# GpSimd's low parts wait for VectorE's last quotient too; v's low part in one piece, a slot sooner; block 1's third h ahead of block 0's last y

## The chip, the cores and the metric

One core of a Trainium2 chip. The time is the device time of one execution, in microseconds. The cores' engines are TensorE (PE, matmuls; PEld is its weight load), VectorE (DVE), ScalarE (ACT), GpSimd (POOL) and SyncE (SP, which issues DMAs). Each works through its own list of instructions in order and waits for the others on semaphores.

## What is computed

```python
def _attn_ref(q, k, v, tau):              # q, k, v: 1 x 6016 x 256
    qn = q / (np.linalg.norm(q, axis=1, keepdims=True) + 1e-06)
    kn = k / (np.linalg.norm(k, axis=1, keepdims=True) + 1e-06)
    s = kn.transpose(0, 2, 1) @ qn / tau
    ...softmax over the last axis gives a...
    return v @ a
def _moe_ref(x, w_in, w_out, a, b):       # w_in 256 x 2048
    h = x @ w_in
    P = a[0] + a[1] * h + a[2] * h2 + a[3] * h3
    Q = 1.0 + np.abs(b[0]) * np.abs(h) + np.abs(b[1]) * h2
    return (P / (Q + 1e-06)) @ w_out
def _moe2_ref(x, w_gate, w_val, w_out):   # w_gate, w_val 256 x 1536
    gate = 1.0 / (1.0 + np.exp(-(x @ w_gate)))
    return gate * (x @ w_val) @ w_out
```

## The kernel before

**Stages.** The first 57 us or so load q and k, form the 256 x 256 scores and their softmax, and fold them with w_in into one matrix m (256 x 2048), so that h = v m. Then 16 blocks of 376 tokens follow. A block has 8 pairs of h tiles (a pair is 2 x 128 of the 2048 hidden columns, a tile of 128 x 752), and 12 tiles of the gated second stage, which run one to two blocks behind. Each block is a `step` of 8 slots (j = 0 to 7), and every engine has a `step` of its own that walks through the same `slots`; blocks 0 and 1 and the last two are written out, the others are a loop.

**High and low parts.** Matmuls in the fast format lose bits, so most operands are split: the high part is a copy in the fast format (ScalarE), the low part what is left, x - hi (VectorE or GpSimd). A product is then three matmuls, hi·hi, hi·lo, lo·hi (`product3`, L906 to L908; `add_y`, L1021 to L1023). GpSimd makes the low parts of the weights (`weights_lo` L404 and, for w2's rows, `weights_lo_rows` L412, one or more pieces a slot as `LATE_LO` lists them), of block 1's v (L419) and, from block 1 on, of each pair's g (L456).

**Block 0.** The numbers of pairs run on: block 0 has pairs 0 to 7, block 1 pairs 8 to 15. In slot j of block 0 TensorE does the h of pair j + 1 (`hidden`) and then the product of pair j - 2 with w1 into y (`add_raw_y`, L1035: 8 unsplit matmuls). `hidden` waits for `horner2` (h of an earlier pair read out of its PSUM bank), `add_raw_y` for `g_ready`. ScalarE turns h into a first polynomial term and |h| (L584, L586; then `h_read` rises), makes `vb` (L593), and a reciprocal as Ln and Exp (`first_seed`, L568, L570). VectorE in `first_slot`: two Horner steps on h, read from PSUM (L813, L815; then `horner2`), a split of m in early slots (L689, PSUM), the quad term (L778, `first_quad`, both inputs in SBUF), then for the pair before the two steps of `first_seeded` (L784, L787, SBUF; `scaled` rises at the second) and last the quotient (L794, `first_quotient`; `g_ready` rises). GpSimd's pieces wait for `h_read` of the slot.

**The seam.** In slot 7 of block 0 TensorE does the first h of block 1 (pair 8), and does it in two halves by c: v's low part is also made in halves by GpSimd, c = 0 at the end of slot 6 (`v_half_ready`) and c = 1 at the start of slot 7 (`v_lo_ready`); `spare_products` (small matmuls on constants, whose result nobody reads) stand between the halves. In block 1 slot 0 has the h of pair 9 and the raw product of pair 6, slot 1 the raw product of pair 7 and then the h of pair 10, slot 2 the h of pair 11 and then the first gate tile. VectorE's slots of block 1 do the same work as L841, L845 (reciprocal's steps), L859, L865 (Horner, PSUM), L878 (quad, SBUF). ScalarE's order in slots 1 and 2 of block 1 is: high part of y (L557), Ln and Exp of pair 9, the table load for the sigmoid (L620), the sigmoid of the first gate (L546), the read of pair 10's h (L627, L630), high part of g (L637). Then come GpSimd's w2 rows, its low part of g (L456) and TensorE's first `add_y` (L1021), ahead of which 6 more spare products stand (`Y_SPARES`). ScalarE's split of v for block 1 (L480) waits for block 0's last h, and SyncE loads the next v once `v_lo_ready` has risen. No order is planned by a program; it is all written by hand.

Of the kernel before, what the change touches and what calls it, by code (L numbers as in the profile page):

```python
# [17 lines left out]
P = 128  # L18


def attention_rational_gated_kernel(nc, q, k, v, tau, w_in, w_out1, coef_a, coef_b, w_gate, w_val, w_out2, out):
# [3 lines left out]
    ALU = mybir.AluOpType  # L25
# [6 lines left out]
    CC = C // P  # L32
# [57 lines left out]
    EARLY, POOL_HI, COEF_AFTER = 6, 6, 6  # L90
    COEF_SPREAD_BEFORE = 9
    LOG_PAIRS, RING = PAIRS + 2, (4, PAIRS + 4)
    FIRST_SPARES, SEAM_SPARES, Y_SPARES = 5, 14, 6
    NORMS_AT, TURN_AT = NT - 14, NT - 2

    with ExitStack() as ctx:
# [3 lines left out]
        def sem(name):  # L100
            return ctx.enter_context(nc.semaphore(name))
# [107 lines left out]
        w_loaded = [sem(f"w_loaded{n}") for n in range(9)]  # L209
        w_hi_ready, w_lo_ready, pool_hi_ready = sem("w_hi_ready"), sem("w_lo_ready"), sem("pool_hi_ready")  # L210
        v_loaded, v_hi_ready, v_lo_ready = sem("v_loaded"), sem("v_hi_ready"), sem("v_lo_ready")
        v_half_ready = sem("v_half_ready")
        h_done, h_read, vb_ready = sem("h_done"), sem("h_read"), sem("vb_ready")
        h_half, h_half_read, half_horner1 = sem("h_half"), sem("h_half_read"), sem("half_horner1")
        o_half, o_half_ready = sem("o_half"), sem("o_half_ready")
# [30 lines left out]
        for n in reversed(range(T2 // 4)):  # L246
            chunks.append((w2_v[:, 4 * n:4 * n + 4, :], w2_hi[:, 4 * n:4 * n + 4, :], w2_lo[:, 4 * n:4 * n + 4, :]))
        W2_AT = len(chunks) - T2 // 4
        LATE_LO = {1: ((6, 0, 4),), 2: ((7, 0, 4),), 3: ((8, 0, 4),), 4: ((9, 0, 4),), 5: ((10, 0, 3),),
                   6: ((10, 3, 4),), 7: ((11, 0, 1),), 8: ((11, 1, 4),), 9: ((12, 0, 3),), 10: ((12, 3, 4),)}  # L250
        assert len(chunks) == 13 and W2_AT == 10 and POOL_HI == EARLY and T2 == 12

        def staged(n):
# [7 lines left out]
        def as_f32(ap):  # L261
            return ap.bitcast(F32)
# [7 lines left out]
        def is_block(i, n):  # L270

            return isinstance(i, int) and i == n
# [110 lines left out]
        @block.gpsimd  # L383
        def _(pool):

            nc.gpsimd.memset(consts[:, 0:1], SEED_BIAS).then_inc(o_stored, 16)
            nc.gpsimd.memset(consts[:, 1:2], -RIPPLE_D)
            nc.gpsimd.memset(consts[:, 2:3], 0.0).then_inc(g_hi_ready, PAIRS)
            nc.gpsimd.memset(consts[:, 3:4], 0.0).then_inc(g_lo_ready, PAIRS)
            nc.gpsimd.memset(norm_guard, 1e-6).then_inc(newton1, LOG_PAIRS)  # L390
            nc.gpsimd.memset(sum_guard, 1e-9).then_inc(e2_ready, LOG_PAIRS)
            nc.gpsimd.memset(q_one, Q_ONE)
            nc.gpsimd.memset(ones[:], 1.0).then_inc(consts_ready, 1)
            nc.gpsimd.memset(ident[:], 0.0).then_inc(ident0, 1)
            pool.wait_ge(ident0, 1)
            nc.gpsimd.affine_select(out=ident[:], in_=ident[:], compare_op=ALU.not_equal, fill=1.0, base=0,
                                    pattern=[[-1, P]], channel_multiplier=1).then_inc(ident_ready, 1)

            def weights_lo(n):
                if n == POOL_HI:  # L400
                    pool.wait_ge(pool_hi_ready, 1)
                else:
                    pool.wait_ge(w_hi_ready, n + 1 if n < POOL_HI else n)
                nc.gpsimd.tensor_tensor(chunks[n][2], staged(n), as_f32(chunks[n][1]),  # L404
                                        ALU.subtract).then_inc(w_lo_ready, 1)

            def weights_lo_rows(n, lo, hi):

                pool.wait_ge(w_hi_ready, n)
                pool.wait_ge(m_done, len(M_TILES) if n == len(chunks) - 1 else M_LOW)  # L410
                pool.wait_ge(w_lo_ready, n)
                part = nc.gpsimd.tensor_tensor(chunks[n][2][:, lo:hi, :], staged(n)[:, lo:hi, :],  # L412
                                               as_f32(chunks[n][1][:, lo:hi, :]), ALU.subtract)
                if hi == 4 or (n, hi) == (len(chunks) - 1, 3):
                    part.then_inc(w_lo_ready, 1)

            def v_lo_half(c):
                pool.wait_ge(v_hi_ready, 2)
                half = nc.gpsimd.tensor_tensor(v_lo[:, c, :], v_in[:, c, :], as_f32(v_hi[:, c, :]), ALU.subtract)  # L419
                if c == 1:  # L420
                    half.then_inc(v_lo_ready, 1)
                else:
                    half.then_inc(v_half_ready, 1)

            def pool_hi():

                pool.wait_ge(w_loaded[STAGE_OF[POOL_HI]], 16)
                pool.wait_ge(quad_ready, 1)
                nc.gpsimd.tensor_copy(chunks[POOL_HI][1], staged(POOL_HI)).then_inc(pool_hi_ready, 1)

            pool.wait_ge(v_lo_ready, 1)
            for n in range(W1_CHUNKS):
                weights_lo(n)
            pool.wait_ge(kq_multiplied, NT)
            for n in range(W1_CHUNKS, EARLY):
                weights_lo(n)
            pool_hi()

            def step(i, first, carry, head, tail):
                for j, now, late, old, gone, early, second, left in slots(i, first, carry, head, tail):  # L440
                    if is_block(i, 0) and j > 0 or is_block(i, 1) and j < 3:
                        pool.wait_ge(h_read, now + 1)
                        if is_block(i, 0) and j == PAIRS - 1:
                            v_lo_half(1)
                        for n_w, lo, hi in LATE_LO[now]:
                            if n_w < W2_AT:
                                weights_lo(n_w)
                            else:
                                weights_lo_rows(n_w, lo, hi)
                        if is_block(i, 0) and j == PAIRS - 2:  # L450
                            v_lo_half(0)
                    if old is not None and not unsplit(old):
                        n = j % 2
                        pool.wait_ge(g_hi_ready, old + 1)
                        wait_count(pool, y_added, old + (-1))
                        nc.gpsimd.tensor_tensor(g_lo[n], g[n], as_f32(g_hi[n]),  # L456
                                                ALU.subtract).then_inc(g_lo_ready, 1)

            steps(pool, step)


# [440 lines left out]
        def _(pe):  # L902
# [30 lines left out]
            def spare_products(count, dst=ps_spare):  # L933
                for _ in range(count):
                    nc.tensor.matmul(dst, ones[:], ones[:], start=True, stop=True)
# [50 lines left out]
            first_hidden(1, 0)  # L986
            first_hidden(1, 1).then_inc(h_done, 1)

            def hidden(i, j, pair, cc=(0, 1)):

                h = hidden_of(i, j)
                if j == 0:
                    pe.wait_ge(v_half_ready if cc == (0,) else v_lo_ready, 1 if cc == (0,) else i + 1)
                if is_block(i, 0) and j == RING[0]:
                    pe.wait_ge(m_lo_ready, M_SPLITS.index(9) + 1)
                elif isinstance(pair, int) and RING[0] < pair < RING[1]:
                    pe.wait_ge(horner2, pair - 1)
                elif not is_block(i, 0) or j > 2:
                    pe.wait_ge(horner2, pair)
                elif j == 2:  # L1000
                    pe.wait_ge(horner2, 1)
                for x in range(2):
                    f = slice((2 * j + x) * P, (2 * j + x + 1) * P)
                    if is_block(i, 0):
                        pe.wait_ge(m_lo_ready, m_splits_for(f.start, f.stop))
                    last = product3(h[:, x, :], [((m_hi[:, c, f], m_lo[:, c, f]), (v_hi[:, c, :], v_lo[:, c, :]))
                                                    for c in cc], begins=(cc[0] == 0), ends=(cc[-1] == 1))
                if cc[-1] == 1:
                    last.then_inc(h_done, 1)

            def add_y(j, pair, block_count):

# [59 lines left out]
            def first_pair(j, old):  # L1072
                if 0 < j < RING[0]:
                    hidden(0, j, j)
                for n_m in M_AT[j] if j < len(M_AT) else ():
                    m_tile(n_m)
                if RING[0] - 1 <= j < PAIRS - 1:
                    hidden(0, j + 1, j + 1)
                elif j == PAIRS - 1:
                    hidden(1, 0, PAIRS, cc=(0,))  # L1080
                    spare_products(SEAM_SPARES, ps_gate[:, 0:P])
                    hidden(1, 0, PAIRS, cc=(1,))
                if old is not None:
                    add_raw_y(old)

            def second_pair(j, old):
                if j == 0:
                    hidden(1, 1, PAIRS + 1)
                if j < 2:
                    add_raw_y(old)  # L1090
                if j == 1:
                    hidden(1, 2, PAIRS + 2)
                elif j == 2:
                    hidden(1, 3, PAIRS + 3)
                elif j == 3:
                    spare_products(Y_SPARES, ps[:, 0, 0:P])
# [59 lines left out]
```

## Time and profile before

| | us |
|---|---|
| median of 3 runs | 1209.54 |
| the three runs | 1207.74, 1209.54, 1209.75 |
| the profiled execution | 1208.97 |
| its span | 1207.0 |
| TensorE busy in the span | 1194.9 |
| VectorE busy | 1066.9 |
| ScalarE busy | 881.3 |
| GpSimd busy | 257.7 |

The span is what the profile covers, from the first to the last instruction; the rest of the profiled execution's time lies around it. All times in the rows are counted from the start of the span. Matmuls overlap each other, so the length of one (0.33 us) is more than the step from one to the next (0.17 us for 376 columns of the fast format). L12 is line 12 of the kernel; "idle before" in brackets is how long the engine had stood and who released it.

### The profile page before, as it was taken

What the parts mean: (1) busy time and instruction counts of PE and PEld (TensorE: products, weight loads), DVE (VectorE), ACT (ScalarE), POOL (GpSimd) and SP (SyncE); (2) the same over time, 40 slices, a digit from 0 to 9 for tenths busy, and PEclk for the clock granted to TensorE, in tenths of its full rate; (3) what the DMA queues carried; (4) which work ended last, traced back from release to release, by engine and by line L of the source; (5) the groups of instructions that cost most, each with busy time, mean ns of one, the idle gap of its engine ahead of it and who ended that gap; (6) DMA issues with size and microseconds to landing.
All of it is one profiled execution on the core that took longest, in us unless ns stands there. A gap on an engine that the chain in (4) does not pass through costs nothing.

```text
span 1207.0 us, 19578 instructions
## 1 busy us (share of the span) xinstructions
PE 1194.9 (99%) x6794; PEld 1168.8 (97%) x6794; DVE 1066.9 (88%) x1369; ACT 881.3 (73%) x1267; POOL 257.7 (21%) x153
## 2 busy tenths in 40 slices
PE   9998999999999999999999999999999999999998
PEld 8876999999999999999999999999999999999998
DVE  7799999899999989999998999999899989989843
ACT  6897777677777867767786777778687777868632
POOL 0442221122122212212121121212122121212110
PEclk9999999999999999999999999999999999999999
DMA  9820000000000000000000000000000000000000
GB/s 367 299 65 13 1 14 14 13 5 7 13 13 13 13 13 13 0 13 13 13 13 13 13 0 13 13 13 13 13 13 0 13 13 13 13 0 13 0 14 14
DMA packets 15868, 33.83 MB, mean 28 GB/s; under 512 B 1383, under 2 KB 6247, under 8 KB 15847
## 3 DMA queue, kind: packets, MB, share of 16 engines
q1 hardware_dynamic: 14982, 32.51, 7.5%
q10 hardware_dynamic: 864, 1.05, 0.2%
q8 instruction: 12, 0.20, 0.1%
q14 instruction: 10, 0.07, 0.0%
HBM read 27.39 MB, written 6.16 MB: 28 GB/s over the span
## 4 chain that ended last, share of the span: by engine, by line
PE 90%; DVE 5%; DMA 1%; SPq 1%; issue 1%; ACT 1%; DVEq 0%; ACTq 0%
PE ps L908 17%; PE ps L906 17%; PE ps L907 17%; PE ps L1021 7%; PE ps L1022 7%; PE ps L1023 7%; PE ps L1060 5%; PE ps L1062 5%; PE ps L1061 5%; DMA kq<-in_q 1%; PE ps L920 1%; SPq L341 1%; DVE work L794 1%; PE ps L1035 1%; PE ps L943 1%
## 5 line engine op out<-in xcount | busy, mean ns | idle before, releaser
L456 POOL TENSOR_TENSOR g_parts<-work,g_parts 128x752 fp32r<-128x752 f32 x120 | 218.7, 1823 | 814.3 <-ACT g_parts L637 814.3
L627 ACT ACTIVATE work<-ps,neg_a 128x752 f32<-128x752 f32 x120 | 117.6, 980 | 143.8 <-PE ps L908 82.3
L906 PE MATMUL ps<-v_hi,m_hi 128*128 128x376 f32 x512 | 174.3, 340 | 0.4 <-DVE work L865 0.2
L908 PE MATMUL ps<-v_hi,m_lo 128*128 128x376 f32 x512 | 171.5, 335 | 0.0
L907 PE MATMUL ps<-v_lo,m_hi 128*128 128x376 f32 x512 | 170.4, 333 | 0.0
L1021 PE MATMUL ps<-g_parts,w_hi 128*128 128x376 f32 x480 | 160.7, 335 | 0.4 <-POOL g_parts L456 0.4
L1022 PE MATMUL ps<-g_parts,w_hi 128*128 128x376 f32 x480 | 160.0, 333 | 0.0
L1023 PE MATMUL ps<-g_parts,w_lo 128*128 128x376 f32 x480 | 159.4, 332 | 0.0
L751 DVE TENSOR_TENSOR work<-work,ps 128x376 f32<-128x376 f32 x192 | 104.0, 541 | 53.3 <-PE ps L908 40.4
L859 DVE TENSOR_TENSOR work<-work,ps 128x752 f32<-128x752 f32 x120 | 112.2, 935 | 38.0 <-ACT work L630 36.4
L663 ACT ACTIVATE work<-work,consts 128x752 f32<-128x752 int32 x118 | 108.4, 919 | 38.8 <-DVE work L878 38.8
L551 ACT ACTIVATE ys<-work 128x376 fp32r<-128x376 f32 x192 | 98.6, 514 | 44.8 <-PE ps L1062 44.7
L1060 PE MATMUL ps<-ys,w_hi 128*128 128x376 f32 x384 | 129.2, 336 | 0.2 <-DVE ys L773 0.2
L908 PE MATMUL ps<-ys,wv_lo 128*128 128x376 f32 x384 | 128.7, 335 | 0.0
L906 PE MATMUL ps<-ys,wg_hi 128*128 128x376 f32 x384 | 127.8, 333 | 0.8 <-DVE ys L768 0.8
L908 PE MATMUL ps<-ys,wg_lo 128*128 128x376 f32 x384 | 128.5, 335 | 0.0
L1062 PE MATMUL ps<-ys,w_lo 128*128 128x376 f32 x384 | 128.5, 335 | 0.0
L906 PE MATMUL ps<-ys,wv_hi 128*128 128x376 f32 x384 | 127.7, 332 | 0.5 <-DVE work L751 0.5
L907 PE MATMUL ps<-ys,wg_hi 128*128 128x376 f32 x384 | 127.9, 333 | 0.0
L1061 PE MATMUL ps<-ys,w_hi 128*128 128x376 f32 x384 | 127.9, 333 | 0.0
L907 PE MATMUL ps<-ys,wv_hi 128*128 128x376 f32 x384 | 127.9, 333 | 0.0
L562 ACT ACTIVATE work<-work,consts 128x752 f32<-128x752 f32 x118 | 108.9, 923 | 24.7 <-DVE work L841 24.7
(131 smaller groups left out, 2876.8 us busy)
## 6 DMA issues: line engine op xcount, KB each, us to landing
work<-in_v SPq DMA_DIRECT2D x16, 376.0 KB, 3.0
out<-work SPq DMA_DIRECT2D x15, 376.0 KB, 2.3
kq<-in_k SPq DMA_DIRECT2D x9, 512.0 KB, 13.2
kq<-in_q SPq DMA_DIRECT2D x9, 512.0 KB, 14.8
before<-in_moe_w_out SPq DMA_DIRECT2D x5, 512.0 KB, 12.6
before<-in_moe_w_in SPq DMA_DIRECT2D x8, 256.0 KB, 7.7
before<-in_moe_w_gate SPq DMA_DIRECT2D x2, 512.0 KB, 9.5
before<-in_moe_w_val SPq DMA_DIRECT2D x2, 512.0 KB, 6.7
```

The costliest lines, as they stand in the source:

```text
L456: nc.gpsimd.tensor_tensor(g_lo[n], g[n], as_f32(g_hi[n]), ALU.subtract).then_inc(g_lo_ready, 1)
L627: nc.scalar.activation(poly[n], h, ACT.Identity, scale=neg_a[:, 3:4], bias=neg_a[:, 2:3])
L859: nc.vector.tensor_tensor(poly[n], poly[n], hidden_of(i, j), ALU.mult).then_inc(horner1, 1)
L906: nc.tensor.matmul(dst, l_hi, r_hi, start=(begins and n == 0), stop=False)
L907: nc.tensor.matmul(dst, l_hi, r_lo, start=False, stop=False)
L908: last = nc.tensor.matmul(dst, l_lo, r_hi, start=False, stop=(ends and n == len(parts) - 1))
L1021: nc.tensor.matmul(acc_y[:, c, :], l_hi, r_hi, start=(j == 0 and x == 0), stop=False)
L1022: nc.tensor.matmul(acc_y[:, c, :], l_hi, r_lo, start=False, stop=False)
L1023: last = nc.tensor.matmul(acc_y[:, c, :], l_lo, r_hi, start=False, stop=(j == PAIRS - 1 and x == 1))
L1060: nc.tensor.matmul(acc_o[:, c, :], l_hi, s_hi[n], start=(m == 0), stop=False)
L1061: nc.tensor.matmul(acc_o[:, c, :], l_hi, s_lo[n], start=False, stop=False)
L1062: last = nc.tensor.matmul(acc_o[:, c, :], l_lo, s_hi[n], start=False, stop=(m == T2 - 1))
```

## The change

On GpSimd, the wait of a slot of block 0 (from slot 2) and of block 1's slot 0 is no longer for `h_read` alone but also for `g_ready` at the slot's number less one, which is the quotient that ends VectorE's slot before. In block 1's slot 1 the second wait is for `scaled` of pair 8. v's low part for block 1 is one instruction of 128 x 752 in slot 6 in place of two of 128 x 376 in slots 6 and 7; the w2 piece (10, 3, 4) moves from slot 6 to slot 7. On TensorE, pair 8's h is done in one go behind `v_lo_ready`; `SEAM_SPARES` goes from 14 to 3 and moves from between its halves to block 1's slot 1, behind the h of pair 10, which now stands ahead of the raw product of pair 7. The semaphore `v_half_ready` goes. The number of products and subtractions in the result is the same.

```diff
-    FIRST_SPARES, SEAM_SPARES, Y_SPARES = 5, 14, 6
+    FIRST_SPARES, SEAM_SPARES, Y_SPARES = 5, 3, 6
...
-                   6: ((10, 3, 4),), 7: ((11, 0, 1),), 8: ((11, 1, 4),), 9: ((12, 0, 3),), 10: ((12, 3, 4),)}
+                   6: (), 7: ((10, 3, 4), (11, 0, 1)), 8: ((11, 1, 4),), 9: ((12, 0, 3),), 10: ((12, 3, 4),)}
...
-            def v_lo_half(c):
+            def first_v_lo():
                 pool.wait_ge(v_hi_ready, 2)
-                half = nc.gpsimd.tensor_tensor(v_lo[:, c, :], v_in[:, c, :], as_f32(v_hi[:, c, :]), ALU.subtract)
-                if c == 1:
-                    half.then_inc(v_lo_ready, 1)
-                else:
-                    half.then_inc(v_half_ready, 1)
+                nc.gpsimd.tensor_tensor(v_lo[:], v_in, as_f32(v_hi[:]), ALU.subtract).then_inc(v_lo_ready, 1)
...
                     if is_block(i, 0) and j > 0 or is_block(i, 1) and j < 3:
                         pool.wait_ge(h_read, now + 1)
-                        if is_block(i, 0) and j == PAIRS - 1:
-                            v_lo_half(1)
+                        if is_block(i, 1) and j == 1:
+                            pool.wait_ge(scaled, now)
+                        elif is_block(i, 0) and j > 1 or is_block(i, 1) and j == 0:
+                            pool.wait_ge(g_ready, now - 1)
                         for n_w, lo, hi in LATE_LO[now]:
...
                         if is_block(i, 0) and j == PAIRS - 2:
-                            v_lo_half(0)
+                            first_v_lo()
...
-            def hidden(i, j, pair, cc=(0, 1)):
+            def hidden(i, j, pair):
...
-                    pe.wait_ge(v_half_ready if cc == (0,) else v_lo_ready, 1 if cc == (0,) else i + 1)
+                    pe.wait_ge(v_lo_ready, i + 1)
...
-                    hidden(1, 0, PAIRS, cc=(0,))
-                    spare_products(SEAM_SPARES, ps_gate[:, 0:P])
-                    hidden(1, 0, PAIRS, cc=(1,))
+                    hidden(1, 0, PAIRS)
...
                 if j == 0:
                     hidden(1, 1, PAIRS + 1)
+                if j == 1:
+                    hidden(1, 2, PAIRS + 2)
+                    spare_products(SEAM_SPARES, ps_gate[:, 0:P])
                 if j < 2:
                     add_raw_y(old)
-                if j == 1:
-                    hidden(1, 2, PAIRS + 2)
                 elif j == 2:
```

## Rows read from the trace of the kernel before

**Rows 1.** The page's list of engines: busy time, share of the span, instructions.

```profile
PE 1194.9 (99%) x6794; PEld 1168.8 (97%) x6794; DVE 1066.9 (88%) x1369; ACT 881.3 (73%) x1267; POOL 257.7 (21%) x153
```

**Rows 2.** Waits from 60 to 125 us: total, times, longest, in us.

```profile
PE ps L1035 <- DVE work L794: 4.6, 4, 2.8
```

**Rows 3.** Chain that ended last, 60 to 130 us: start, length, piece.

```profile
101.98 2.40 DVE work L794
...
109.98 4.49 PE ps L1035 x8
...
120.08 0.97 ACT work L627
```

**Rows 4.** VectorE by time: start and length in us, line, tiles, idle before.

```profile
81.59 0.93 DVE L778 TENSOR_TENSOR work<-work 128x752 f32<-128x752 f32 x1
...
84.39 0.94 DVE L794 SCALAR_TENSOR_TENSOR work<-work 128x752 f32<-128x752 f32 x1
...
89.95 1.27 DVE L794 SCALAR_TENSOR_TENSOR work<-work 128x752 f32<-128x752 f32 x1
...
95.83 1.53 DVE L794 SCALAR_TENSOR_TENSOR work<-work 128x752 f32<-128x752 f32 x1
...
101.98 2.40 DVE L794 SCALAR_TENSOR_TENSOR work<-work 128x752 f32<-128x752 f32 x1
...
109.84 0.93 DVE L841 SCALAR_TENSOR_TENSOR work<-work 128x752 f32<-128x752 f32 x1
...
113.48 0.93 DVE L878 TENSOR_TENSOR work<-work 128x752 f32<-128x752 f32 x1
...
118.99 0.94 DVE L794 SCALAR_TENSOR_TENSOR work<-work 128x752 f32<-128x752 f32 x1
...
120.74 0.55 DVE L751 TENSOR_TENSOR work<-work,ps 128x376 f32<-128x376 f32 x1 [0.80 <-PE ps L908]
...
123.66 1.47 DVE L878 TENSOR_TENSOR work<-work 128x752 f32<-128x752 f32 x1
```

**Rows 5.** GpSimd by time, the same columns.

```profile
78.96 2.69 POOL L404 TENSOR_TENSOR wv_lo<-before,wv_hi 128x1024 fp32r<-128x1024 f32 x1 [3.41 <-ACT work L586]
...
84.39 2.63 POOL L412 TENSOR_TENSOR w_lo<-before,w_hi 128x768 fp32r<-128x768 f32 x1 [2.75 <-ACT work L586]
...
95.36 1.21 POOL L419 TENSOR_TENSOR v_lo<-work,v_hi 128x376 fp32r<-128x376 f32 x1 [3.14 <-ACT work L586]
...
101.03 2.54 POOL L412 TENSOR_TENSOR w_lo<-work,w_hi 128x768 fp32r<-128x768 f32 x1 [3.07 <-ACT work L630]
...
110.73 2.63 POOL L412 TENSOR_TENSOR w_lo<-work,w_hi 128x768 fp32r<-128x768 f32 x1 [7.16 <-ACT work L630]
...
122.53 1.79 POOL L456 TENSOR_TENSOR g_parts<-work,g_parts 128x752 fp32r<-128x752 f32 x1
```

**Rows 6.** TensorE by time, the same columns.

```profile
94.93 3.29 PE L935 MATMUL ps<-ones 128*128 128x128 f32 x28
...
99.08 2.69 PE L1035 MATMUL ps<-work,before 128*128 128x376 f32 x8
...
121.49 0.33 PE L906 MATMUL ps<-ys,wv_hi 128*128 128x376 f32 x1
...
124.38 0.44 PE L1021 MATMUL ps<-g_parts,w_hi 128*128 128x376 f32 x1 [0.36 <-POOL g_parts L456]
```

**Rows 7.** Stretches: busy time of each engine, granted clock (PEclk), DMA share.

```profile
107.30:110.00 2.70, 0.02 (x1) 0.02 (x1) 2.59 (x4) 2.65 (x4) 0.00 (x0) 1.00 0.00 0
...
111.00:112.00 1.00, 1.00 (x3) 0.46 (x2) 1.00 (x2) 0.70 (x1) 1.00 (x1) 0.50 0.00 0
```

**Rows 8.** ScalarE by time, the columns of the timelines.

```profile
115.20 0.92 ACT L568 ACTIVATE work<-work,consts 128x752 f32<-128x752 f32 x1
...
117.00 1.28 ACT L620 ACT_TABLE_LOAD   x1
...
119.70 0.48 ACT L546 ACTIVATE work<-ps 128x376 f32<-128x376 f32 x1 [1.42 <-PE ps L908]
```

More of the change, by code:

```diff
@@ L211, in attention_rational_gated_kernel @@
         v_loaded, v_hi_ready, v_lo_ready = sem("v_loaded"), sem("v_hi_ready"), sem("v_lo_ready")
-        v_half_ready = sem("v_half_ready")
         h_done, h_read, vb_ready = sem("h_done"), sem("h_read"), sem("vb_ready")
@@ L1006, in hidden @@
                     last = product3(h[:, x, :], [((m_hi[:, c, f], m_lo[:, c, f]), (v_hi[:, c, :], v_lo[:, c, :]))
-                                                    for c in cc], begins=(cc[0] == 0), ends=(cc[-1] == 1))
-                if cc[-1] == 1:
-                    last.then_inc(h_done, 1)
+                                                    for c in range(CC)])
+                last.then_inc(h_done, 1)
             def add_y(j, pair, block_count):
```

## The prediction, made before the change was run

> **What bounds the kernel now.** Read three views in this order. First the page's list of engines: TensorE is busy 1194.9 of 1207.0 us, VectorE 1066.9 [rows 1]. From this the change, which touches only slots of block 0 and the start of block 1, can give back at most the 12.1 us in which TensorE stands still, plus any time in which it is busy at a low clock; everything after the seam runs at TensorE's rate, so an instant saved at the seam arrives unchanged at the end. Second, the waits in the seam's stretch: TensorE waits 4.6 us in 4 pieces for VectorE's L794, the longest 2.8 us [rows 2]; L794 is `first_quotient`, the last VectorE instruction of each slot of block 0. Third, the chain of waits: through this stretch it runs on VectorE, has a 2.40 us quotient at 101.98, leaves VectorE with quotient 7, enters TensorE at 109.98 with the raw product of pair 7, and comes out over ScalarE's L627 at 120.08 [rows 3]. The order of work, not TensorE, sets the time from about 81 to 124 us.
>
> Two things in this stretch are longer than they need be. (a) Quotients. A quotient with nothing beside it takes 0.94 us (84.39, 118.99); those of slots 5, 6 and 7 take 1.27, 1.53 and 2.40 [rows 4]. Each long one begins while a GpSimd subtraction runs: the GpSimd piece at 101.03 lasts to 103.57 [rows 5], and the quotient that began at 101.98 ends at 104.38, 0.81 us after it [rows 4]. So the VectorE instruction did not run slower, it stood until GpSimd let go and then ran. The converse shows too: the GpSimd piece that starts beside the quotient at 84.39 takes 2.63 us for 768 columns, where 752 columns take 1.79 us at 122.53 [rows 5]; it stood 0.8 us. Excluded are VectorE's instructions that read PSUM: those behind 110.73, beside a GpSimd piece, are not delayed (L878 starts on time at 113.48) [rows 4, 5]. L878 at 123.66, three SBUF operands, takes 1.47 us instead of 0.93 for the same reason [rows 4], so the lock hits L778/L878 as well as quotients. (b) The clock. TensorE does nothing from 107.30 to 110.00 and then has a granted clock of 0.50 (1.2 GHz) from 111.00 to 112.00 [rows 7]; the eight raw matmuls at 109.98 take 4.49 us [rows 3], the same eight at 99.08 take 2.69 [rows 6].
>
> **The change, part by part.** I follow VectorE up to quotient 7, then the path to the first y product of block 1 that TensorE does with split operands, L1021 at 124.38 [rows 6], from where the pattern repeats.
>
> Slot 4: GpSimd now waits for quotient 2; its piece was issued at 78.96 and lasted 2.69 us, to 81.65 [rows 5], being held by that quotient anyway. With a semaphore's passage on top (I take 0.1 to 0.15 us, what lies between the end of one engine's work and the start of the other's in these rows) it ends at about 81.8, and L778, due at 81.59 [rows 4], stands 0.2 us. **Loss 0.2.** Queued behind the waiting GpSimd instruction is only its next piece. Slots 2 and 3: `h_read` comes no earlier than the quotient there; nothing.
>
> Slot 5: the piece at 84.39 begins after quotient 3 instead of beside it, and ends some 0.1 later against L778. **Loss 0.1.** Quotient 4 (89.95) starts before any GpSimd work, since GpSimd now waits for it and has no weight piece in slot 6: 1.27 - 0.94 = **gain 0.33** [rows 4].
>
> Slot 6: v's low part, 752 columns in one, starts when `v_hi` and quotient 4 are done, 91.4 to 91.5, and takes the 1.8 us of an equal shape (122.53) [rows 5]: until 93.3. VectorE meanwhile runs its two PSUM instructions, and L778, due at about 93.0, stands. **Loss 0.25** (0 to 0.5, the latter if ScalarE is late with `v_hi`). Quotient 5 (95.83) is free: the half of v's low part at 95.36 [rows 5] is gone and the two 256-column pieces wait for this quotient: 1.53 - 0.94 = **gain 0.59**. The two pieces (some 1.6 us) lie beside the next slot's PSUM instructions, 1.87 us long.
>
> Slot 7: the 768-column piece, at 101.03 before [rows 5], waits for quotient 6: 2.40 - 0.94 = **gain 1.46** [rows 4]. It now lies beside L859 and L865 and ends about when L878 is due: **loss 0.1**. Who waits behind GpSimd: `w_lo_ready` for the gate, met at 112 against a gate that starts after 114.
>
> Sum for the end of quotient 7: -(0.33+0.59+1.46) + (0.2+0.1+0.25+0.1) = -1.7 us, so 108.2 instead of 109.9.
>
> TensorE's side. Of the 28 small products at 94.93 (3.29 us) [rows 6] six records remain, about 0.7 us, and elsewhere. The long ones stood before the raw product of pair 5, which was ready at 97.36 and started at 99.08; now it starts when quotient 5 ends, 97.0. TensorE has slack here: it waits for quotients 5 and 6, about 1.2 and 0.9 us. Pair 10's h (12 matmuls, 2.05 us at a step of 0.17; all of the page's matmuls give 1194.9 / 6794 = 0.176 [rows 1]) moves into the hole at 107 us before quotient 7; it needs pair 8's `horner2`, done by 104.5, and its bank is free by then. With it and the six spares the hole of 2.76 us shrinks to about 0.3 us, so I expect the clock to stay at 2.4 GHz and the raw product of pair 7 to take 2.7 us: 108.3 to 110.9. Behind it stands pair 11's h, now waiting for pair 9's `horner2`.
>
> Path behind quotient 7. From the start of L841 (109.84) to the end of L878 (113.48 + 0.93 = 114.41) VectorE has 4.57 us without a hole [rows 4]; now 0.1 more, because the 768-column piece at 110.73 [rows 5] is issued only behind L845. L841 starts at 108.15, so pair 9's quad ends at 112.8. ScalarE's Ln began at 115.20 because y's high part stood before it; the pair Ln and Exp takes 1.8 us, then the table load at 117.00 lasts 1.28, and the sigmoid began at 119.70 because the gate's product was late [rows 8]. Now y's high part (raw product done 110.9) comes at 111.8, so Ln starts at 112.9, the table is loaded at 116.0, and pair 11's h (from 112.0) lets the gate's product end at about 115.3. The sigmoid goes at 116.0: 3.7 before 119.70. From sigmoid to L1021 the two branches take what they took: 124.38 - 119.70 = 4.68 over ScalarE and GpSimd. The other one runs over quotient 9 and `times_value`: Ln and Exp end at 114.7, then three instructions in a row on VectorE, 2.9 us by the lengths of L841 and L794, 0.55 for the product with the value [rows 4], and on TensorE six matmuls (1.0) and the 12 small records of the spare products behind them (12 x 3.29 / 28 = 1.4 [rows 6]): 120.6 to 120.7. Both say L1021 starts at 120.7 instead of 124.38: **-3.7 us**. Of this 1.7 us are the freed quotients and the rest is the order: block 1's h in the hole and full clock behind it. What is late next is VectorE itself, then the table load.
>
> The Trainium skill bears on this in two places. SBUF — State Buffer, Who interferes with whom, states that VectorE and GpSimd hold a shared port pair as an exclusive lock for a whole instruction and that two SBUF inputs suffice; the 0.81 us after GpSimd's end agrees, and a sharing of bandwidth would have given back less than the 1.46. TensorE: Matmul & The Clock Gate, HAM oscillation, speaks against thinning the spare products: idle gaps between bursts put the clock back. That is the second rival below.
>
> **The sum.** The profiled execution took 1208.97 us (span 1207.0); 1208.97 - 3.7 = 1205.3. The median of the three runs is 1209.54, 0.57 above, which would give 1205.8; I write **1205.6**. Bounds: the unknown sizes are slot 6's loss (0 to 0.5), the other three overlaps (0.4 together, could be 0 to 1.0), and whether the quotients lose all of 2.38. That is 1 us either side: 1204.5 to 1206.8.
>
> **Rivals.** (1) *A new low clock in another place.* TensorE now has about 1.2, 0.9, 0.3 and 1.0 us idle between 95 and 112, where small products filled 3.3 us. For it: one hole of 2.7 us did cost the clock [rows 7]. Against: the other three waits there, 1.8 us together [rows 2], did not. If it falls before quotient 7 there is slack for part; if it falls across the raw product of pair 7 and pair 11's h it costs 4.49 - 2.69 = 1.8 us: 1207.4. (2) *The collisions move rather than go*: L778 and L878 stand for what the quotients no longer do. Then only the order's part is left, -2.0: 1207.5. Against: only 0.1 to 0.3 us of each piece overhangs the PSUM instructions. (3) *Nothing*: the path was not this one, or the hole is refilled by a later wait (the table load, which has 0.5 us to spare over the gate): 1209. (4) *Slower*: one mechanism, the low clock between 95 and 107. With fewer fillers TensorE at 1.2 GHz would take 4.5 for each raw product and twice 2.05 for each h, 8.6 us a slot where VectorE needs 89.95 - 84.39 = 5.6 [rows 4]; TensorE becomes the bound there and loses 3.0 us a slot, in two slots 6.0 against the gain of 3.7: 1211.3. It decides from 1.2 slots at low clock (3.7 / 3.0).
>
> **How the numbers follow.** Forecast 0.66, rival 1 0.11, rival 2 0.10, rival 3 0.08, rival 4 0.05. The range reaches from 1204.2 to 1207.8, taking in rivals 1 and 2. A measurement of this kernel can tell about 0.2% (2.4 us, so 1207.1) from no change: faster 0.68 (the forecast and a little of rivals 1 and 2), same 0.26, slower 0.06.
>
> **What would show it.** Quotients of slots 5, 6, 7 (L794's successor) at 0.94 us; one v low part of about 1.8 us; the raw product of pair 7 at 2.7 us with clock 1.00 throughout; the longest TensorE wait near 1.2 us; the first L1021-like product at about 120.7 us. Wrong if some `work<-work` VectorE instruction of 1.3 us or more appears in slots 4 to 7, if the granted clock is 0.50 anywhere, or if the ScalarE table load no longer ends by 116.

## The result

| | before | changed |
|---|---|---|
| median of 10 runs, us | 1209.33 | 1205.47 |
| lowest and highest, us | 1207.29, 1209.84 | 1204.70, 1205.78 |
| ratio, 95% interval | | 0.9972 [0.9962, 0.9981] |
| span of the profiled execution, us | 1207.0 | 1203.7 |

The time fell by 3.9 us, 0.28%. 1205.6 had been predicted. One thing in the table asks for an explanation: the ten runs of the kernel before lie in two groups, four from 1207.29 to 1207.92 and six from 1209.15 to 1209.84, with nothing between. Those of the changed kernel lie within 1.1 us, in one group.

The trace of the changed kernel starts slot 4 of block 0 (L810) at 80.01 us, that of before at 79.31; this 0.70 us comes from the load phase, which the change does not touch (it is there already at 50 us), and is taken off below wherever two traces are compared. It is scatter between executions: in the ten traces of this document slot 4 starts anywhere from 79.31 to 80.56 us. The line numbers are 1 to 4 lower: L791 is the quotient, L775 and L875 the quad terms, L1031 the raw product, L1017 the split y product.

**The page.** Answers [rows 1]: TensorE is busy 3.0 us less, VectorE 2.2 and GpSimd 3.9; nearly all of the last is time that GpSimd used to stand inside its own instructions.

```profile
PE 1191.9 (99%) x6772; PEld 1165.5 (97%) x6772; DVE 1064.7 (88%) x1369; ACT 881.3 (73%) x1267; POOL 253.8 (21%) x152
```

**VectorE by time.** Answers [rows 4]; columns are start, length (us), engine, line, operation, tiles. The quotients of slots 4 to 7 and of pair 7 all take 0.94, where three took 1.27, 1.53 and 2.40. The two quad terms that were to stand (wait inside the instruction), in slots 4 and 6, take 1.13 and 1.21. One collision is left as it was, behind the part that the change touches: the quad term at 120.36 takes 1.47, as the one at 123.66 did [rows 4], beside GpSimd's low part of g.

```profile
80.01 0.93 DVE L810 TENSOR_TENSOR work<-work,ps 128x752 f32<-128x752 f32 x1
...
82.28 1.13 DVE L775 TENSOR_TENSOR work<-work 128x752 f32<-128x752 f32 x1
...
85.29 0.94 DVE L791 SCALAR_TENSOR_TENSOR work<-work 128x752 f32<-128x752 f32 x1
...
88.03 0.96 DVE L775 TENSOR_TENSOR work<-work 128x752 f32<-128x752 f32 x1
...
90.87 0.94 DVE L791 SCALAR_TENSOR_TENSOR work<-work 128x752 f32<-128x752 f32 x1
...
93.61 1.21 DVE L775 TENSOR_TENSOR work<-work 128x752 f32<-128x752 f32 x1
...
96.70 0.94 DVE L791 SCALAR_TENSOR_TENSOR work<-work 128x752 f32<-128x752 f32 x1
...
102.25 0.94 DVE L791 SCALAR_TENSOR_TENSOR work<-work 128x752 f32<-128x752 f32 x1
...
104.99 0.96 DVE L875 TENSOR_TENSOR work<-work 128x752 f32<-128x752 f32 x1
...
107.83 0.94 DVE L791 SCALAR_TENSOR_TENSOR work<-work 128x752 f32<-128x752 f32 x1
...
112.33 0.94 DVE L875 TENSOR_TENSOR work<-work 128x752 f32<-128x752 f32 x1
...
120.36 1.47 DVE L875 TENSOR_TENSOR work<-work 128x752 f32<-128x752 f32 x1
```

**GpSimd by time.** Answers [rows 5]. The 768-column pieces take 1.83, 1.82 and 1.81 us instead of 2.63, 2.54 and 2.63: they no longer start beside a VectorE instruction with two SBUF inputs. v's low part is one instruction, let go by its high part (L477); for the weights' pieces the bracket now names L791, the quotient, and in block 1's slot 1 L842, the step that raises `scaled`.

```profile
80.23 2.39 POOL L403 TENSOR_TENSOR wv_lo<-before,wv_hi 128x1024 fp32r<-128x1024 f32 x1 [3.94 <-DVE work L791]
86.37 1.83 POOL L411 TENSOR_TENSOR w_lo<-before,w_hi 128x768 fp32r<-128x768 f32 x1 [3.75 <-DVE work L791]
92.22 1.80 POOL L418 TENSOR_TENSOR v_lo<-work,v_hi 128x752 fp32r<-128x752 f32 x1 [4.02 <-ACT v_hi L477]
...
103.33 1.82 POOL L411 TENSOR_TENSOR w_lo<-work,w_hi 128x768 fp32r<-128x768 f32 x1 [3.92 <-DVE work L791]
110.66 1.81 POOL L411 TENSOR_TENSOR w_lo<-work,w_hi 128x768 fp32r<-128x768 f32 x1 [5.51 <-DVE work L842]
```

**TensorE and ScalarE by time.** Answer [rows 6, 8]. Pair 10's h begins at 105.59, and the six small records behind it (107.93) end as quotient 7 is done, so the raw product of pair 7 starts at 108.82 without a wait and takes 2.79 us where it took 4.49 [rows 3]. The split y product starts at 121.09, which with the 0.70 taken off is 3.99 us sooner than 124.38. The table load ends as the sigmoid starts: 115.11 + 1.28 = 116.39.

```profile
97.69 2.79 PE L1031 MATMUL ps<-work,before 128*128 128x376 f32 x8 [0.98 <-DVE work L791]
...
103.25 2.79 PE L1031 MATMUL ps<-work,before 128*128 128x376 f32 x8 [0.69 <-DVE work L791]
105.59 0.62 PE L903 MATMUL ps<-v_hi,m_hi 128*128 128x376 f32 x1
...
107.93 0.83 PE L932 MATMUL ps<-ones 128*128 128x128 f32 x6
108.82 2.79 PE L1031 MATMUL ps<-work,before 128*128 128x376 f32 x8
112.46 0.44 PE L903 MATMUL ps<-v_hi,m_hi 128*128 128x376 f32 x1 [0.85 <-DVE work L862]
...
121.09 0.44 PE L1017 MATMUL ps<-g_parts,w_hi 128*128 128x376 f32 x1
```

```profile
113.31 0.92 ACT L565 ACTIVATE work<-work,consts 128x752 f32<-128x752 f32 x1 [0.86 <-DVE work L875]
...
115.11 1.28 ACT L617 ACT_TABLE_LOAD   x1
116.41 0.48 ACT L543 ACTIVATE work<-ps 128x376 f32<-128x376 f32 x1
```

**Stretches.** Answers [rows 7]; columns are the stretch, its length, busy time of PE, PEld, DVE, ACT, POOL, then the granted clock. It is 1.00 where it was 0.50.

```profile
109.00:112.00 3.00, 2.62 (x8) 1.26 (x8) 2.96 (x4) 1.84 (x3) 1.34 (x1) 1.00 0.00 0
```

### The profile page after: what moved, and what is told of

Its sections match the earlier page's. It is cut to its first block, busy times and chain, and to the rows that moved or that the text cites. A ratio compares the mean times of both kernels' runs of the same rounds, so it can differ in the third digit from the quotient of the medians.

```text
span 1203.7 us, 19532 instructions
## 1 busy us (share of the span) xinstructions
PE 1191.9 (99%) x6772; PEld 1165.5 (97%) x6772; DVE 1064.7 (88%) x1369; ACT 881.3 (73%) x1267; POOL 253.8 (21%) x152
## 4 chain that ended last, share of the span: by engine, by line
PE 90%; DVE 5%; DMA 2%; SPq 1%; issue 1%; ACT 1%; DVEq 0%; ACTq 0%
PE ps L905 17%; PE ps L903 17%; PE ps L904 17%; PE ps L1017 7%; PE ps L1018 7%; PE ps L1019 7%; PE ps L1056 5%; PE ps L1058 5%; PE ps L1057 5%; DMA kq<-in_q 2%; PE ps L917 1%; SPq L340 1%; SPq L342 1%; PE ps L940 1%; DVE work L875 0%
## 5 line engine op out<-in xcount | busy, mean ns | idle before, releaser
L1017 PE MATMUL ps<-g_parts,w_hi 128*128 128x376 f32 x480 | 160.7, 335 | 0.0
```

Source lines behind the costliest of these rows:

```text
L1017: nc.tensor.matmul(acc_y[:, c, :], l_hi, r_hi, start=(j == 0 and x == 0), stop=False)
```

## The experiments

Two causes can be switched one by one: whether GpSimd's pieces collide with the quotients, and whether TensorE has the 2.8 us hole ahead of the raw product of pair 7. All times are medians, beside runs of the kernel before on the same chip: 1209.19 us (29 runs, 1207.61 to 1211.22) for the first four, 1209.28 (28 runs, 1207.12 to 1210.50) for the last four. The line numbers move with each edit: the quotient is L787 in the runs without the waits, L798 in the one with the waits alone, L794 in those that change only TensorE, L791 or L793 in the others; the raw product is L1027, L1039, L1035 and L1031.

### The change without the waits

```diff
-                        if is_block(i, 1) and j == 1:
-                            pool.wait_ge(scaled, now)
-                        elif is_block(i, 0) and j > 1 or is_block(i, 1) and j == 0:
-                            pool.wait_ge(g_ready, now - 1)
```

> The changed kernel without its added waits of GpSimd (on the quotient, and on pair 8's scaled); the rest of the change stands. Theory (GpSimd and VectorE exclude each other, and quotients pay for it): the quotient of pair 6 is again about 2.4 us, that of pair 5 between 1.3 and 1.7 (two 256-column pieces begin beside it), that of pair 4 stays 0.94 since slot 6 has no weight piece any more; the slot 4 stand of 0.2 us in the quad term goes. Quotient 7 ends 1.8 us later than in the changed kernel, the first split y product too, and the time is 1207.0 to 1207.5, clock 1.00. Rival (the waits are worth nothing, only TensorE's order is): 1205.5, as the changed kernel.

Measured: 1207.57 us (11 runs, 1206.20 to 1208.55), ratio 0.9986 [0.9977, 0.9995]. VectorE by time:

```profile
96.89 1.27 DVE L787 SCALAR_TENSOR_TENSOR work<-work 128x752 f32<-128x752 f32 x1
...
102.77 2.37 DVE L787 SCALAR_TENSOR_TENSOR work<-work 128x752 f32<-128x752 f32 x1
```

GpSimd by time, and TensorE's raw product of pair 6:

```profile
96.50 0.87 POOL L411 TENSOR_TENSOR w_lo<-before,w_hi 128x256 fp32r<-128x256 f32 x1 [2.28 <-ACT work L579]
97.53 1.22 POOL L411 TENSOR_TENSOR w_lo<-work,w_hi 128x256 fp32r<-128x256 f32 x1 [0.17 <-POOL w_lo L411]
101.81 2.54 POOL L411 TENSOR_TENSOR w_lo<-work,w_hi 128x768 fp32r<-128x768 f32 x1 [3.06 <-ACT work L623]
```

```profile
105.19 2.79 PE L1027 MATMUL ps<-work,before 128*128 128x376 f32 x8 [2.14 <-DVE work L787]
```

The quotients of pairs 4, 5 and 6 are 0.94, 1.27 and 2.37, the second just under the 1.3 to 1.7 that was expected, and each long one can be added up: GpSimd's piece at 96.50 is over at 97.37, and 0.79 us later quotient 5 is done; the one at 101.81 is over at 104.35, and quotient 6 is done 0.79 later. The second small piece (97.53, 1.22 instead of 0.73) stood in its turn behind the quotient. By the medians the waits are worth 1207.57 - 1205.47 = 2.1 us. The expected range ended at 1207.5, and the trace says less: from the start of slot 4 to the first split y product it has 42.60 us against 41.08 in the changed kernel, 1.5 more. Part of the 2.38 us is kept without the waits: quotient 4 is free already, since slot 6 has no weight piece. The raw product of pair 6 waits 2.14 us and the clock stays at 1.00 in this trace; in one of the eleven executions (1208.40 us) the mean granted clock on record is 0.998, so that such a wait never costs the clock is not shown.

### The waits alone

```diff
                         pool.wait_ge(h_read, now + 1)
+                        if is_block(i, 1) and j == 1:
+                            pool.wait_ge(scaled, now)
+                        elif is_block(i, 0) and j > 1 or is_block(i, 1) and j == 0:
+                            pool.wait_ge(g_ready, now - 1)
```

> The kernel before with the added waits of GpSimd alone; v's low part in halves, the 14 spare products and TensorE's order as before. Theory: all quotients at 0.94 us, quotient 7 ends 1.7 us sooner. TensorE's hole before the raw product of pair 7 shrinks from 2.8 to about 1.5 us, so the clock stays at 2.4 GHz, and the time is 1206.0 to 1207.3. Rival (the order is what counts): above 1208.5, the clock still 0.50 for a stretch.

Measured: 1205.68 us (7 runs, 1205.07 to 1206.06), ratio 0.9973 [0.9962, 0.9984]. That is below the expected 1206.0, and no more than 0.2 us above the whole change: nearly all of the gain is in four lines. The quotients of pairs 3 to 7 all take 0.94; here is the one that took 2.40, then TensorE by time:

```profile
101.77 0.94 DVE L798 SCALAR_TENSOR_TENSOR work<-work 128x752 f32<-128x752 f32 x1
```

```profile
95.10 3.29 PE L939 MATMUL ps<-ones 128*128 128x128 f32 x28
...
99.48 2.69 PE L1039 MATMUL ps<-work,before 128*128 128x376 f32 x8
...
104.06 2.69 PE L1039 MATMUL ps<-work,before 128*128 128x376 f32 x8
108.37 2.79 PE L1039 MATMUL ps<-work,before 128*128 128x376 f32 x8 [1.63 <-DVE work L798]
```

The hole ahead of the raw product of pair 7 is 1.63 us here (the bracket), and the eight matmuls take 2.79: full clock. The 28 small products at 95.10 are still there; they push the raw product of pair 5 to 99.48 and so that of pair 6 to 104.06, and this shortens the hole. Quotient 7 alone being sooner would not shorten it: quotient 6 is sooner too, and without the small products the hole is 2.77 us again, as the run with the old order shows below.

### TensorE's order alone

```diff
+                if j == 1:
+                    hidden(1, 2, PAIRS + 2)
                 if j < 2:
                     add_raw_y(old)
-                if j == 1:
-                    hidden(1, 2, PAIRS + 2)
```

> The kernel before with pair 10's h ahead of the raw product of pair 7, and nothing else. Theory: quotient 7 still ends at about 109.9 us in the trace, but TensorE's hole is some 0.7 us instead of 2.8, the clock stays 1.00 and the raw product takes 2.7 us: the slower of the two groups of times that the kernel before has (1209.2 to 1209.8) goes, and the time is 1207.0 to 1207.7. Rival (the freed quotients are all of the gain): 1209.3 as before. Rival (order alone does it all): 1205.5.

Measured: 1207.41 us (11 runs, 1206.98 to 1208.53), ratio 0.9989 [0.9980, 0.9998]. Of the 11 runs 9 are at or below 1207.71. TensorE by time:

```profile
107.28 0.62 PE L906 MATMUL ps<-v_hi,m_hi 128*128 128x376 f32 x1
...
110.48 2.79 PE L1035 MATMUL ps<-work,before 128*128 128x376 f32 x8 [0.70 <-DVE work L794]
```

The hole is 0.70 us, the raw product takes 2.79, and the quotients are as long as before. The order gains 1.8 us without a quotient freed.

### The hole filled with small products

```diff
+                if j == 1:
+                    spare_products(10, ps_gate[:, 0:P])
                 if j < 2:
                     add_raw_y(old)
```

> The kernel before with 10 more spare products (about 2.3 us of TensorE) in the hole ahead of the raw product of pair 7: no work moves, only the clock can. Theory (the times of the kernel before lie in two groups, 1207.3 to 1207.9 and 1209.2 to 1209.8, because the hole costs the clock in some executions and not in others): all times fall in the lower group, 1207.3 to 1207.9, and the raw product of pair 7 takes 2.7 to 2.8 us. Rival (the two groups have another cause): both groups stay, median about 1209.3.

Measured: 1207.86 us (11 runs, 1207.56 to 1209.07), ratio 0.9992 [0.9983, 1.0001]. Seven of the runs are within 1207.56 to 1207.88, three at 1208.08 to 1208.45, one at 1209.07; the median is 1.3 us under that of the kernel before, and its upper group, in which 19 of the 29 runs lay (1209.09 or above), has all but gone. The interval reaches 1.0001, so the ratio alone does not show a gain; that one of eleven executions lies where 19 of 29 lay does. TensorE by time:

```profile
107.33 2.39 PE L935 MATMUL ps<-ones 128*128 128x128 f32 x20
110.25 2.79 PE L1035 MATMUL ps<-work,before 128*128 128x376 f32 x8 [0.52 <-DVE work L794]
```

No useful work moved, TensorE got 2.39 us of work whose result nobody reads, and the kernel became faster. What the hole costs is the clock. The order alone, in the run above, is 0.45 us better than that. That all times would fall below 1207.9 did not come true: four of the eleven lie above. Their mean granted clock on record is 1.000 like that of the other seven, so their excess is not the clock; the load phase scatters by as much between traces, but which part it is in these executions is open.

### v's low part alone

```diff
-                        if is_block(i, 1) and j == 1:
-                            pool.wait_ge(scaled, now)
-                        elif is_block(i, 0) and j > 1 or is_block(i, 1) and j == 0:
-                            pool.wait_ge(g_ready, now - 1)
...
-                if j == 1:
-                    hidden(1, 2, PAIRS + 2)
-                    spare_products(SEAM_SPARES, ps_gate[:, 0:P])
                 if j < 2:
                     add_raw_y(old)
+                if j == 1:
+                    hidden(1, 2, PAIRS + 2)
```

(against the changed kernel)

> Of the change only v's low part in one piece in slot 6 (with the w2 piece moved to slot 7 and pair 8's h in one go); no added waits, TensorE's order of before, no spare products at the seam. Theory: quotient 4 is free (0.94), the quad term of slot 6 stands 0.27, quotient 5 takes 1.27 and quotient 6 2.4, as in the run without the waits; the raw product of pair 7 finds a hole of 2.8 us ahead of it and the low clock is back in most executions: two groups of times, about 1207.5 and 1209.2, median above 1208.5. Rival (a sooner v gains by itself): under 1207.5.

Measured: 1209.02 us (11 runs, 1207.47 to 1211.01), ratio 0.9996 [0.9987, 1.0005]: no gain, and the two groups are back, five runs up to 1208.17 and five from 1209.02 to 1209.91, with one at 1211.01. The mean granted clock on record divides the same way: 0.999 in the first five, 0.998 in the next five, 0.997 in the last, which is the one that was profiled. TensorE by time, and stretches:

```profile
105.33 2.79 PE L1027 MATMUL ps<-work,before 128*128 128x376 f32 x8 [2.13 <-DVE work L787]
110.88 5.38 PE L1027 MATMUL ps<-work,before 128*128 128x376 f32 x8 [2.75 <-DVE work L787]
115.50 1.07 PE L899 MATMUL ps<-v_hi,m_hi 128*128 128x376 f32 x1
```

```profile
111.00:112.00 1.00, 1.00 (x2) 0.71 (x3) 1.00 (x2) 0.97 (x2) 0.36 (x1) 0.50 0.00 0
...
115.00:116.00 1.00, 1.00 (x4) 0.47 (x2) 0.32 (x1) 0.00 (x0) 0.00 (x0) 0.50 0.00 0
```

A hole of 2.75 us, and behind it the clock at 0.50 for longer than in the trace of before, until past 117 us: the eight raw matmuls take 5.38 us and the h behind them begins at half rate too.

### GpSimd's piece beside other instructions of VectorE

```diff
-                        elif is_block(i, 0) and j > 1 or is_block(i, 1) and j == 0:
+                        elif is_block(i, 1) and j == 0:
+                            pool.wait_ge(horner2, now + 1)
+                        elif is_block(i, 0) and j > 1:
                             pool.wait_ge(g_ready, now - 1)
```

> The changed kernel, but in block 1's slot 0 GpSimd's 768-column piece waits for horner2 of pair 8 in place of quotient 6: it then falls beside VectorE's instructions with two SBUF inputs (quad, t and scaled of the pair) and no longer beside the two that read PSUM. Theory (exclusion with any such VectorE instruction, not only the quotient; the seam's path is VectorE): the step behind the quad term stands for nearly the whole piece, about 1.8 us, all other parts as in the changed kernel, and the time is 1207.0 to 1207.5. Rival (only the quotient is sensitive, or the engine has slack here): 1205.5. Rival (GpSimd gives way to VectorE's queue each time): 1205.5 with a long GpSimd piece.

Measured: 1206.95 us (11 runs, 1206.25 to 1207.73), ratio 0.9984 [0.9975, 0.9993], 1.5 above the changed kernel and 0.05 under the range expected. L858 and L864 are the two Horner steps that read PSUM, L877 the quad term, L783 and L786 the two steps of the reciprocal. VectorE by time, then GpSimd:

```profile
103.77 1.00 DVE L864 SCALAR_TENSOR_TENSOR work<-work,neg_a,ps 128x752 f32<-128x752 f32 x1
104.68 0.94 DVE L877 TENSOR_TENSOR work<-work 128x752 f32<-128x752 f32 x1
105.53 2.59 DVE L783 SCALAR_TENSOR_TENSOR work<-work 128x752 f32<-128x752 f32 x1
108.04 0.99 DVE L786 SCALAR_TENSOR_TENSOR work<-work,neg_a 128x752 f32<-128x752 f32 x1
```

```profile
104.90 2.42 POOL L411 TENSOR_TENSOR w_lo<-work,w_hi 128x768 fp32r<-128x768 f32 x1 [5.80 <-DVE work L864]
```

GpSimd's piece is issued at 104.90 beside L877 (two SBUF inputs), stands until that is over, and then goes ahead of L783, which takes 2.59 instead of 0.94. So the collision is not a matter of the quotient: this step pays as the quotient did, 1.65 us here where 1.8 was expected. GpSimd does not yield to VectorE's list either: here the one that stood while the other ran went next, as VectorE did between the two small pieces of the run without the waits. More than these two cases no trace shows. The raw product of pair 7 found a hole of 1.68 us in this run, and the clock stayed at 1.00. The columns here and in the next run are the stretch, its length, busy time of PE, the granted clock, the DMA share and GB/s:

```profile
110.00:111.00 1.00, 0.86 (x3) 1.00 0.00 0
```

### The old order without small products

```diff
-                if j == 1:
-                    hidden(1, 2, PAIRS + 2)
-                    spare_products(SEAM_SPARES, ps_gate[:, 0:P])
                 if j < 2:
                     add_raw_y(old)
+                if j == 1:
+                    hidden(1, 2, PAIRS + 2)
```

(against the changed kernel)

> The changed kernel with the raw product of pair 7 ahead of pair 10's h again and no spare products at the seam; waits and v's low part as in the changed kernel. Theory: quotients as in the changed kernel; the raw product of pair 6 ends 106.0 and that of pair 7 begins 108.8, so the hole is 2.8 us again (the run with the waits alone kept it at 1.6, because its spare products pushed the raw product of pair 6 back). The low clock comes back in part of the executions and costs 1.8: two groups, 1205.5 and 1207.3. Rival (the order has no worth once the quotients are free): 1205.5 alone.

Measured: 1206.95 us (11 runs, 1205.55 to 1207.85), ratio 0.9982 [0.9973, 0.9991]. Three runs lie at 1205.55 to 1205.87, seven at 1206.68 to 1207.85, one between: spread as expected over both values, less cleanly divided. TensorE by time:

```profile
108.32 4.49 PE L1031 MATMUL ps<-work,before 128*128 128x376 f32 x8 [2.77 <-DVE work L791]
```

```profile
110.00:111.00 1.00, 1.00 (x3) 0.50 0.00 0
```

The quotients are as in the changed kernel (the raw product of pair 7 can start at 108.32), but the hole is 2.77 us and the low clock is back: 4.49 us again. By the medians the order with its small products is worth 1206.95 - 1205.47 = 1.5 us with the quotients free, as long as nothing else keeps the hole short.

### The waits from slot 5 on

```diff
-                        elif is_block(i, 0) and j > 1 or is_block(i, 1) and j == 0:
+                        elif is_block(i, 0) and j > 4 or is_block(i, 1) and j == 0:
```

> The changed kernel with the added waits only from slot 5 of block 0 on. Theory: in slot 4 the 1024-column piece starts beside quotient 2 again (2.69 us) and ends before the quad term, which goes from 1.13 to 0.93 us: 0.2 us sooner from there on, 1205.0 to 1205.5, within what ten runs can tell. Rival (the early waits matter): above 1206.

Measured: 1205.21 us (6 runs, 1204.91 to 1205.35), ratio 0.9968 [0.9956, 0.9980]. The quad term of slot 4 is no longer among VectorE's instructions of 1 us or more, and the piece in slot 4 takes 2.69 us again. VectorE, then GpSimd:

```profile
82.32 0.93 DVE L775 TENSOR_TENSOR work<-work 128x752 f32<-128x752 f32 x1
```

```profile
79.69 2.69 POOL L403 TENSOR_TENSOR wv_lo<-before,wv_hi 128x1024 fp32r<-128x1024 f32 x1 [3.41 <-ACT work L583]
```

The median is 0.26 us below the changed kernel, which lies inside the spread of both; that it is better is what the traces say (40.90 us from slot 4 to the first split y product instead of 41.08), not what the times show.

### Together

| quotients | hole of 1.7 us or less (clock 1.00 in the trace) | hole of 2.8 us (clock 0.50 behind it in the trace) |
|---|---|---|
| collide | 1207.41 order; 1207.57 no waits; 1207.86 filled | 1209.3 before; 1209.02 v only |
| free | 1205.47 changed; 1205.68 waits; 1205.21 from slot 5 | 1206.95 old order |

"no waits" belongs in the first column though it waits 2.14 us for quotient 6, one product earlier. The run with the wait on `horner2` is left out: it has a collision of its own. Taken as means of the cells (1207.61 and 1209.15 above, 1205.45 and 1206.95 below), the freed quotients are worth 2.16 us in the first column and 2.20 in the second, the short hole 1.54 in the first row and 1.50 in the second. That the two agree so closely is partly chance: each median stands for 6 to 29 executions, some with the clock kept and some not, and the load phase scatters beneath all of them.

The traces leave both out when they are read from the start of slot 4 (L810 and its likes) to the first split y product (L1017 and its likes). In us, one profiled execution each:

| quotients | clock kept, pair 10's h first | clock kept, old order | clock 0.50 behind the hole, old order |
|---|---|---|---|
| collide | 42.93 (order) | 43.38 (filled) | 45.07 (before) |
| free | 41.08 (changed) | 41.56 (waits) | 43.20 (old order) |

Down the columns the quotients are worth 1.85, 1.82 and 1.87 us. From the third column to the second the clock is worth 1.69 and 1.64, from the second to the first pair 10's h ahead of the raw product 0.45 and 0.48 (the runs behind the second figure also differ in v's low part and the small products). The three parts add up to the 3.99 us between before and changed.

## Why the prediction was right

**Quotients.** 2.38 us were to come back and 0.65 to be lost. All three quotients are 0.94. Lost: 0.20 in slot 4 (predicted 0.2), 0.03 in slot 5 (0.1), 0.27 in slot 6 (0.25), 0.03 in block 1's slot 0 (0.1). Quotient 7 starts at 107.83 - 0.70 = 107.13 against 108.98: 1.85 us sooner, 1.7 predicted. The lengths of pieces and the exclusion read from [rows 4, 5] carried this; the run without the waits and the one with the wait on `horner2` show that it is the mechanism.

**TensorE.** Waits ahead of the raw products of pairs 5 and 6 and of pair 11's h were forecast at 1.2, 0.9 and 1.0 us and are 0.98, 0.69 and 0.85; the hole ahead of that of pair 7 was forecast at 0.3 and is closed. The 0.3 was a slip of the working: its own terms, 2.76 less 2.05 for the h less 0.7 for the small records, leave nothing (the six records take 0.83). None of this is on the path, which stays on VectorE.

**Behind quotient 7.** The 0.1 us that pair 9's quad was to stand did not occur (0.94). Ln, Exp and table load run without a gap (113.31 to 116.39) and the sigmoid follows at once, as worked out. The load ends at 115.69 with the 0.70 taken off, so the sign "by 116" holds. The split y product is 3.99 us sooner than before, against 3.7. The 0.3 us that the sum was short are the 0.15 of the quotients' part, the 0.1 here and rounding. In the profiled spans 0.70 of it was lost again in the load phase (1207.0 - 1203.7 = 3.3); the medians differ by 3.9.

**Where the working was wrong.** It gave the freed quotients 1.7 us and called the other 2.0 the order's: block 1's h in the hole and full clock behind it. The sizes are near, 1.85 and 2.14, but the second is two things. Some 1.67 us are the clock's, and for these the order is not needed; its own share is 0.46. The waits alone reach 1205.68: the 28 small products, which that run keeps, hold the raw product of pair 6 back, the hole is 1.63 us, and the clock stays up with the old order. The order alone, and the small products alone, also keep it up. The clock's share is earned by each of three means, and only once. The step that failed is the one that put the moved h and the clock in one term; without a run in which the one stood without the other it could not be split. The sum survived because every one of these ways leads to a short hole.

There was luck in it too. The sum started from a profiled execution (1208.97) of the upper of two groups, which the prediction did not know of. Had that been one of 1207.7, in which the clock presumably stayed up (no such execution of the kernel before was profiled), the trace would have shown a gain of about 2 us.

**Rivals.** A new low clock did not appear: 1.00 throughout the seam, and a mean of 1.000 in nine of the ten executions (0.999 in the tenth, 1205.47 us). The Trainium skill's page TensorE: Matmul & The Clock Gate (HAM oscillation) was set against thinning the small products; its rule that idle gaps bring the clock down agrees with the traces of before, of v's low part alone and of the old order, and these show which gap counted: one of 2.8 us, while a single wait of 2.14 us and a hole of 1.68 us did not in the executions that were profiled. That collisions only move fell too: 0.5 us of 2.4 moved. The Trainium skill's page SBUF — State Buffer (Who interferes with whom) calls the shared port pair an exclusive lock and says that the order of issue decides who blocks; the run on `horner2` agrees, with L783 at 2.59 us behind GpSimd's 2.42.

## What to carry to other kernels

When an instruction of VectorE is now and then 1.3 or 2.4 us and its siblings are 0.94, look at what GpSimd runs at that moment: start its piece with a wait behind the last two-SBUF-input instruction of the slot, so that it lies beside those that read PSUM. A hole in TensorE's list can cost the clock behind it besides its own length (here 1.7 us behind a hole of 2.8), so before moving work into it, see whether the hole was a symptom of such a collision. Where a kernel's times lie in two groups, find out first which of them the profile shows.

## What the runs showed of the hardware that was not expected

The cost of the clock is a matter of the single execution: of 28 runs of the kernel before, with its hole of 2.8 us, 10 took 1207.12 to 1208.26 us and 18 took 1208.91 to 1210.50. No trace shows one of the first ten, but the mean granted clock, on record for every execution, goes with the time: 0.999 to 1.000 in these ten and 0.997 to 0.999 in the 18; among the 29 of the other set it is 1.000 in nine of the ten up to 1208.64 us, 0.999 in the tenth, and 0.997 to 0.999 in the 19 above. And it comes in more than one size: in the profiled execution of v's low part alone the granted clock was still 0.50 from 115 to 117 us, where that of before was back at 1.00, the raw product took 5.38 us instead of 4.49, and the whole 1211.01 us, the highest of its eleven. Among the 29 runs of the kernel before two were at 1210.79 and 1211.22; they have the same mean clock as that execution, 0.997, and no other of the 29 is so low, which speaks for the same cause, though neither was profiled. Why one execution loses the clock behind the same hole and another does not is open.
